# Moving the first two expert tiles' up products into the dense layer's tail, column tiles for the last logits, and paired ninth query groups

### What is the reference?

```python
# linear attention: batch 8, 8 heads, 576 rows each, head width 64
def phi(x):                                   # w_phi: 64 x 128
    proj = x @ w_phi
    proj = proj - np.max(np.abs(proj), axis=-1, keepdims=True)
    return np.concatenate([np.exp(proj), np.exp(-proj)], axis=-1)
q_p, k_p = phi(q), phi(k)
kv = np.einsum('bhsf,bhsd->bhfd', k_p, v)
z = np.sum(k_p, axis=2)
num = np.einsum('bhsf,bhfd->bhsd', q_p, kv)
den = np.einsum('bhsf,bhf->bhs', q_p, z)[..., None] + 1e-06
x = (num / den).transpose(0, 2, 1, 3).reshape(4608, 512)

# dense layer: 512 -> 2048 -> 512
h = x @ w_in
x = (h * np.cos(h)) @ w_out

# eight experts, 512 -> 1024 -> 512, each row goes to one
logits = x @ w_gate + modality_bias[modality_id]
e_idx = np.argmax(logits, axis=1)
probs = softmax(logits)
for e in range(8):
    mask = e_idx == e
    h = np.maximum(x[mask] @ w1[e], 0.0)
    out[mask] = gate_w[mask, None] * (h @ w2[e])   # gate_w: the row's own probability
```

### What does the change do?

In attention, the ninth group of 64 query rows of head 0 and that of head 1 now run side by side as one pair of column tiles, so that neither is computed twice; the unused quarter of that place in the accumulator is set to 1 once, and ScalarE copies the turned rows in three pieces (128x512 and two of 64x64) instead of one. In the dense layer's last block, the rows of expert tile 0 are transposed ahead of the last output products; after these come half of tile 0's up products, the last block's transposes, the other half, the transposes of tile 1's rows, the logits as pairs of 64-column tiles, and tile 1's up products. The expert stage then begins with the last block's counting, tile 0's hidden values and its down products; the lists are turned one tile later than before, the plan is made after tile 1's hidden values instead of after tile 0's, and the rows of tile 3 are fetched and transposed later, behind tile 1's down products. PSUM and SBUF places are shared accordingly. The down products and the transposes of the hidden values are the lines of before, put into functions (`down_products`, `transpose_hidden`).

```diff
             def attend_pe(pe):
                 pe.wait_ge(consts, 4)
+                pe.wait_ge(num_cleared, 1)
...
-                        for h in range(2):
-                            for g in range(GROUPS):
-                                for s in range(2):
-                                    for u in range(2):
-                                        at = h * SEQ + min(g * P + u * DH, SEQ - DH)
-                                        ins = nc.tensor.matmul(num_rows[u * DH:(u + 1) * DH, h, g, :],
-                                                               eq[mpar][:, s, at:at + DH], kvs[mpar][:, 2 * h + s, :],
-                                                               start=(s == 0), stop=(s == 1))
+                        two_tiles = [((h, g, 0), (h, g, 1)) for h in range(2) for g in range(GROUPS - 1)]
+
+                        two_tiles.append(((0, GROUPS - 1, 0), (1, GROUPS - 1, 1)))
+                        for tiles in two_tiles:
+                            for s in range(2):
+                                for h, g, u in tiles:
+                                    at = h * SEQ + min(g * P + u * DH, SEQ - DH)
+                                    ins = nc.tensor.matmul(num_rows[u * DH:(u + 1) * DH, h, g, :],
+                                                           eq[mpar][:, s, at:at + DH], kvs[mpar][:, 2 * h + s, :],
+                                                           start=(s == 0), stop=(s == 1))
                         ins.then_inc(num_done, 1)
...
-                        nc.scalar.activation(xo[par_was][:, :], x_turned[:, 0:SEQ], ACT.Copy).then_inc(xo_done, 1)
+                        full = (GROUPS - 1) * P
+                        nc.scalar.activation(xo[par_was][:, 0:full], x_turned[:, 0:full], ACT.Copy)
+                        for h in range(2):
+                            on = slice(h * DH, (h + 1) * DH)
+                            ins = nc.scalar.activation(xo[par_was][on, full:SEQ],
+                                                       x_turned[on, full + h * DH:full + (h + 1) * DH], ACT.Copy)
+                        ins.then_inc(xo_done, 1)
...
+                nc.vector.memset(num_rows[:, :, GROUPS - 1, :], 1.0).then_inc(num_cleared, 1)
...
+            r_hi, r_lo = (x_lo[0][:, n, :].rearrange("p (c r) -> p c r", r=P) for n in range(2))
+            likely = [likely_rows[:, n, :] for n in range(2)]
+            hid = place[:, DM:DM + FE]
...
+            ps_r, ps_hid = ps_h[0], ps_h[1:3]
+            tail_banks = [ps_t] + ps_y[1:BT]
...
+                    pool.wait_ge(rT_done, 1)
+                    pool.wait_ge(likely_done, 1)
+                    nc.gpsimd.indirect_dma_start(rows[0], None, x2_dram,
+                                                 bass.IndirectOffsetOnAxis(ap=fetch[:, 2:3], axis=0),
+                                                 bounds_check=pool.to_reg(ROWS - 1), oob_is_err=False).then_inc(fetched[0], 16)
...
                         if not split:
                             outputs(i, FT - 2)
+                            transpose_rows(0)
                             outputs(i, FT - 1, last=True)
 
+                    def transpose_rows(t):
+                        if t == 0:
+                            pe.wait_ge(g_done, FT * (NBLK - 1) + FT - 3)
+                        pe.wait_ge(fetched[t], 16)
+                        wait(pe, rlo_done, t)
+                        for c in range(KD):
+                            ins = nc.tensor.transpose(ps_r[:, c * P:(c + 1) * P], rows[t][:, c * P:(c + 1) * P], ident[:, :])
+                        ins.then_inc(rT_done, 1)
+
+                    def up_products(t, chunks):
+                        if chunks[0] == 0:
+                            for ready in w_ready:
+                                pe.wait_ge(ready, 4 * PARTS)
+                            pe.wait_ge(rlo_done, t + 1)
+                            wait(pe, relu_act, t)
+                            wait(pe, relu_dve, t)
+                        for c in chunks:
+                            for n, (x, s) in enumerate(((r_hi, 0), (r_hi, 1), (r_lo, 0))):
+                                for h in range(2):
+                                    ins = nc.tensor.matmul(ps_hid[h][:, :], x[:, c, :], w_all[:, 0, 2 * c + h, s, :],
+                                                           start=(c == 0 and n == 0), stop=(c == KD - 1 and n == 2))
+                        if chunks[-1] == KD - 1:
+                            ins.then_inc(up_done, 1)
 
                     step(LAST, False, True, True, part="begin")
                     pe.sem_inc(x2T_done, KD)
@@ -981,22 +1036,27 @@
                     pe.sem_inc(logits_turned, 1)
                     blocks(pe, body)
 
-                    banks = [ps_t] + ps_h
+                    pe.wait_ge(g_done, FT * NBLK)
+                    up_products(0, range(0, KD // 2))
                     pe.wait_ge(placed, NBLK)
-                    pe.wait_ge(g_done, FT * NBLK)
-                    for j in range(BT):
-                        pe.wait_ge((x2_act, x2_dve)[j % 2], 2 * (NBLK - 1) + j // 2 + 1)
-                        for c in range(KD):
-                            ins = nc.tensor.transpose(banks[c][:, j * P:(j + 1) * P], x2[:, j, c * P:(c + 1) * P], ident[:, :])
-                            if j == BT - 1:
-                                ins.then_inc(x2T_done, 1)
+                    for done in (x2_act, x2_dve):
+                        pe.wait_ge(done, 2 * NBLK)
+                    for c in range(KD):
+                        for j in range(BT):
+                            ins = nc.tensor.transpose(tail_banks[c][:, j * P:(j + 1) * P], x2[:, j, c * P:(c + 1) * P], ident[:, :])
+                        ins.then_inc(x2T_done, 1)
+                    up_products(0, range(KD // 2, KD))
+                    transpose_rows(1)
                     for done in (tail_act, tail_dve):
                         pe.wait_ge(done, KD // 2)
                     for j in range(BT):
                         for c in range(KD):
-                            ins = nc.tensor.matmul(ps_y[0][:, j * NE:(j + 1) * NE], x2T[c][:, j * P:(j + 1) * P],
-                                                   gate_w[:, c, :], start=(c == 0), stop=(c == KD - 1))
+                            for u in range(2):
+                                ins = nc.tensor.matmul(ps_y[0][u * DH:(u + 1) * DH, j * NE:(j + 1) * NE],
+                                                       x2T[c][:, j * P + u * DH:j * P + (u + 1) * DH],
+                                                       gate_w[:, c, :], start=(c == 0), stop=(c == KD - 1))
                     ins.then_inc(logits_turned, 1)
+                    up_products(1, range(KD))
...
+                    def rows_high(t):
+                        act.wait_ge(rT_done, t + 1)
+                        wait(act, up_done, t)
+                        nc.scalar.activation(r_hi[:, :, :].rearrange("p c r -> p (c r)"), ps_r[:, :], ACT.Copy).then_inc(rhi_done, 1)
+                        nc.scalar.activation(likely[t], rows[t][:, DM:WIDE], ACT.Exp).then_inc(likely_done, 1)
+
                     blocks(act, body)
+                    rows_high(0)
                     act.wait_ge(x2T_done, KD * NBLK)
                     act.wait_ge(x2_stored, 16 * NBLK)
                     for j in range(0, BT, 2):
@@ -1074,7 +1141,11 @@
                     act.wait_ge(glo_done, FT * NBLK)
                     for c in range(0, KD, 2):
                         act.wait_ge(x2T_done, KD * NBLK + c + 1)
-                        nc.scalar.activation(x2T[c][:, :], ([ps_t] + ps_h)[c][:, :], ACT.Copy).then_inc(tail_act, 1)
+                        nc.scalar.activation(x2T[c][:, :], tail_banks[c][:, :], ACT.Copy).then_inc(tail_act, 1)
+                    act.wait_ge(up_done, 1)
+                    act.wait_ge(x2_stored, 16 * (NBLK + 1))
+                    nc.scalar.activation(hid[:, 0:512], ps_hid[0][:, :], ACT.Relu).then_inc(relu_act, 1)
+                    rows_high(1)
...
+                    def rows_low(t):
+                        dve.wait_ge(rhi_done, t + 1)
+                        nc.vector.tensor_tensor(r_lo[:, :, :].rearrange("p c r -> p (c r)"), ps_r[:, :],
+                                                r_hi[:, :, :].rearrange("p c r -> p (c r)").bitcast(F32),
+                                                ALU.subtract).then_inc(rlo_done, 1)
+
                     blocks(dve, body)
+                    rows_low(0)
                     dve.wait_ge(x2T_done, KD * NBLK)
                     dve.wait_ge(x2_stored, 16 * NBLK)
                     for j in range(1, BT, 2):
@@ -1283,7 +1361,11 @@
                         cp(x2[:, j, :], ps_y[j][:, :]).then_inc(x2_dve, 1)
                     for c in range(1, KD, 2):
                         dve.wait_ge(x2T_done, KD * NBLK + c + 1)
-                        cp(x2T[c][:, :], ([ps_t] + ps_h)[c][:, :]).then_inc(tail_dve, 1)
```

(210 more changed lines are left out.)

### What did one profiled run look like?

One profiled execution on the slowest core, in us unless ns is written; L12 is line 12 of the kernel. 1 busy time (PEld: TensorE's weight loads), 2 busy tenths in 40 slices (PEclk: granted clock), 3 DMA queues, 4 the chain that ended last, 5 costly groups with the idle time before them and its releaser, 6 DMA issues. The chain is left out here.

```text
span 1663.2 us, 36700 instructions
## 1 busy us (share of the span) xinstructions
PE 1626.7 (98%) x12835; PEld 1368.6 (82%) x12836; DVE 998.3 (60%) x1902; ACT 718.8 (43%) x1648; POOL 456.0 (27%) x580
## 2 busy tenths in 40 slices
PE   7999999999999999999999999998999999999996
PEld 6988989778888888888888888887788888888885
DVE  4666666577777777877777777765533223323331
ACT  6878888644444444444444444332211111111111
POOL 2323233342423333232423233301211212212121
PEclk9999999999999999999999999999999999999999
DMA  5555555354545353553535353323521151107500
GB/s 174 189 203 174 196 193 177 135 203 169 188 136 194 135 187 134 155 174 133 189 133 196 133 191 140 105 105 114 197 84 38 46 221 58 45 33 276 209 31 18
DMA packets 82834, 241.63 MB, mean 145 GB/s; under 512 B 16065, under 2 KB 16450, under 8 KB 77392
## 3 DMA queue, kind: packets, MB, share of 16 engines
q1 hardware_dynamic: 72400, 212.29, 36.6%
q0 software_dynamic: 10368, 28.53, 5.2%
HBM read 144.28 MB, written 98.65 MB: 146 GB/s over the span
## 5 line engine op out<-in xcount | busy, mean ns | idle before, releaser
L941 PE MATMUL ps_y<-weights,g_hi 128*128 128x512 f32 x1152 | 355.6, 390 | 4.1 <-DVE g_lo L1227 4.1
L824 POOL TENSOR_TENSOR e_split<-e_split 128x512 fp32r<-128x512 f32 x128 | 165.0, 1289 | 452.6 <-ACT e_split L1057 452.6
L941 PEld LDWEIGHTS ps_y<-weights,g_hi 128*128 128x128 f32 x1152 | 215.6, 188 | 51.6 <-DVE g_lo L1227 7.3
L1051 ACT ACTIVATE angle<-angle,half_pi 128x512 f32<-128x512 f32 x144 | 104.4, 725 | 305.4 <-DVE angle L1247 305.4
L941 PE MATMUL ps_y<-weights,g_lo 128*128 128x512 f32 x576 | 224.3, 389 | 0.0
L925 PE MATMUL ps_h<-x_hi,weights 128*128 128x512 f32 x640 | 213.4, 394 | 0.0
L1538 PE MATMUL ps_out<-weights,t_hi 128*128 (+1 forms) x624 | 196.6, 396 | 2.0 <-DVE t_lo L1723 2.0
L925 PE MATMUL ps_h<-x_odd,weights 128*128 128x512 f32 x768 | 187.5, 393 | 0.0
L1522 PE MATMUL ps_hid<-weights,r_hi 128*128 (+1 forms) x624 | 172.4, 398 | 2.0 <-DVE r_lo L1694 1.5
L925 PEld LDWEIGHTS ps_h<-x_odd,weights 128*128 128x128 f32 x768 | 142.4, 188 | 29.0
L1235 DVE TENSOR_SCALAR turns<-turns 128x512 f32<-128x512 f32 x144 | 75.2, 523 | 142.1 <-ACT turns L1035 133.9
(11 more groups left out here) (218 smaller groups left out, 2970.4 us busy)
## 6 DMA issues: line engine op xcount, KB each, us to landing
expert_weights_split<-e_split SPq DMA_DIRECT2D x128, 512.0 KB, 2.7
weights<-expert_weights_split SPq DMA_DIRECT2D x40, 1024.0 KB, 6.4
e_split<-in_moe_w SPq DMA_DIRECT2D x128, 256.0 KB, 2.7
vv<-in_v_pad SPq DMA_DIRECT2D x32, 640.0 KB, 4.4
place<-in_qk_t SPq DMA_DIRECT2D x16, 576.0 KB, 5.8
qk<-in_qk_t SPq DMA_DIRECT2D x16, 576.0 KB, 6.1
x_transposed<-room POOLq DMA_DIRECT2D x32, 288.0 KB, 5.1
x_rows<-place SPq DMA_DIRECT2D x9, 1024.0 KB, 5.8
```

Of the source, the lines that this page charges most:

```text
L824: nc.gpsimd.tensor_tensor(e_split[f % 2][:, 1, :], e_split[f % 2][:, 1, :].bitcast(F32), e_split[f % 2][:, 0, :].bitcast(F32), ALU.subtrac ...
L941: ins = nc.tensor.matmul(ps_y[j][:, :], x, wout_s[:, f, s, :], start=(f == 0 and n == 0), stop=(f == FT - 1 and n == 2))
L1051: nc.scalar.activation(angle[f % 2][:, :], angle[f % 2][:, :], ACT.Sin, bias=half_pi[:, 0:1], scale=-1.0).then_inc(cos_done, 1)
```

### How long did it take before?

| | us |
|---|---|
| median of 3 runs | 1664.37 |
| lowest, highest | 1663.49, 1665.06 |
| the profiled execution | 1664.86 |
| its span | 1663.2 |
| TensorE matmuls (PE) busy | 1626.7 (98%) |
| VectorE (DVE) busy | 998.3 (60%) |
| ScalarE (ACT) busy | 718.8 (43%) |
| GpSimd (POOL) busy | 456.0 (27%) |

### What was expected?

TensorE was taken to bound both changed places, attention and the passage from dense layer to expert stage. 1664.4 - 7.5 (attention) - 7.5 (passage: 10 less about 2.5 of waiting) = 1649.4 us, range 1645 to 1655.

### Did it help?

About level: a run takes 0.45% less time than it did.

| | before | after |
|---|---|---|
| median of 5 runs, us | 1665.02 | 1656.65 |
| lowest to highest, us | 1663.49 to 1666.54 | 1655.53 to 1658.14 |
| the profiled execution, us | 1664.86 | 1655.53 |
| its span, us | 1663.2 | 1653.9 |

The ratio of after to before is 0.9955, with a 95% interval of 0.9945 to 0.9966: faster by 8.4 us between the medians (7.5 us by the ratio), clear of 0.2%, but 7.25 us slower than forecast and 1.65 us above the range.

A forecast was written before the change was run, and what follows sets the result against it.

The forecast's parts named there:

- the join's gain: Between dense layer and expert stage: 10 us less, about 2.5 us of it lost waiting for tile 3's rows, net 7.5.
- Attention, forecast at 7.5 us: Numerators of a head pair: four of forty products go, 0.255 us times 32 pairs, 8 us, of which 7.5 kept.
- two more copies for a pair: Attention, ScalarE: its spare 43 us over some 25 pairs, 1.7 us each, should hold two small extra copies per pair.
- The join up to the first down products: From the end of the dense products to the first down products: 31 us become 20.5, 10 us less.
- the 20.5 us that had been laid end to end: Same stretch, summed: up products 11, block transposes 2, logits 2.1, other transposes 1.5, counting 1.4, waits for split hidden values 2.5.
- The half clock: Counting and first up products (7.90 us instead of 5.50): up products filling the waits should keep TensorE's clock up.
- The logits: Between dense layer and expert stage: the logits shrink from 4.6 us to about 2.
- What was given back: Start of the expert stage: TensorE expected to wait about 2.5 us for tile 3's rows.
- the chain: Expert stage: list, slots and fetch of tile 3 follow VectorE's plan; TensorE waits about 2.5 us for the rows.
- The prediction's way to a slower time: Later plan delays second expert's weights and tile 3's rows, ScalarE's copies enter attention's path: 5 us lost, 1669 us; slower 0.02.

The follow-up runs named there:

- the join alone: Changed kernel with attention put back as before, so only the passage from dense layer to expert stage is changed: 1664.47 us, ratio 0.9998.

### Why the prediction missed: attention held, the join's gain went into one wait

**The main cause.** The change gained 8.4 us (7.5 by the ratio, 0.9955) instead of the forecast 15, and what it gained comes from attention. With the attention part alone the kernel took 1657.07 us, 6.9 less than before (ratio 0.9956); with the join alone it took 1664.47 us, no different from before (0.9998, interval 0.9989 to 1.0008). The join's gain was real and was lost again between the down products of tile 1 and those of tile 2: TensorE waited 7.01 us there for the rows of tile 3, the fourth tile, which were being fetched beside bulk loads of weights, and ran at a lower clock behind the wait.

**Attention, forecast at 7.5 us: right.** The step was a tenth off the numerators of each pair of heads, on an engine that was busy for all of a window of 240 us. The pair's period fell by 0.23 us, from 9.50 to 9.27, which is 7.4 us for 32 pairs, and 6.9 in the timed runs. That ScalarE could bear two more copies for a pair held too: it was busy for 208 us of those 240, and TensorE never waited in them.

**The join up to the first down products, forecast at 10 us less: right.** From the end of the dense products to the first down products it took 19.67 us instead of 30.7, 11.05 less, against the 20.5 us that had been laid end to end. The half clock disappeared, as forecast: before, the granted clock was 0.50 while experts were counted, which is 1.2 GHz, and the first up products behind it took 7.90 us; with up products among the waits it stayed at 1.00, 2.4 GHz, up to the late wait. The logits shrank from 4.6 us to 1.96. The Trainium skill, "TensorEngine Tiling (Array Packing)", section Overview, says under Theoretical Speedup that a dimension of at most 64 gives up to twice the rate. The traces agree: before, the instructions of full width started every 0.11 us while the clock was full, which makes 3.5 us for 32, and the 64 narrow ones take 1.96, which is 1.8 times as fast.

**What was given back, forecast at 2.5 us: this is the step that failed.** The prediction had named the chain: the lists, the slots and the fetch of tile 3's rows now stand behind VectorE's plan, and TensorE waits for those rows. It sized the wait at about 2.5 us without a row for it, and put nothing in for other transfers beside the fetch or for a lower clock behind the wait. The plan also releases eight loads of 1 MB of the second expert's weights; two of them had been issued when the gather was, the first 0.84 us before it. The DMA engines were busy for 0.97 of the following 7 us, and the gather took 7.4 us to land. TensorE waited 7.01 us, its granted clock fell (0.66 over the wait and 0.73 behind it), and the next up products took 6.90 us instead of 5.73. From tile 1's down products to tile 2's it took 22.7 us instead of 12.3: 10.4 us lost, against the 11.05 gained up to tile 0's down products and 0.3 more up to tile 1's, less the 0.4 us that the transposes moved in front of the last dense products take there. What is left by the traces, about half a us, is too small for the timed runs of the join alone (0.9998) to show.

**What the wait is made of.** With the weights' loads held until the rows had landed, the gather took 3.4 us, the wait fell to 2.95 us, the up products to 5.83, and the kernel took 1652.77 us. Some 4 us of the wait, and a us of slow products behind it, were the sharing of the DMA engines; the 2.95 us left, from the late plan and the gather's own 3.4 us, are close to the 2.5 of the prediction, which gave no working for it. With VectorE making the slots before the plan, the gather was issued 3.0 us earlier relative to the down products, with no load of weights in flight, TensorE's matmuls no longer waited for the rows, and the kernel took 1649.49 us, which is where the forecast (1649.4) had been. The agreement of the totals does not make the forecast right, since that kernel is another one. The Trainium skill, "DMA: Bandwidth & Descriptors", section Queues, rings and completion order, says that each DMA engine goes round-robin between the queue rows that have work, a packet at a time. The runs show the sharing, 7.4 us instead of 3.4, and not the turns: of the two loads ahead of the gather the second, issued 0.3 us before it, landed at 1187.0, and the gather at 1187.2, so that no run here tells taking turns from going in the order of issue.

**What was feared and did not happen.** The prediction's way to a slower time was that the later plan holds back the second expert's weights, and that ScalarE's extra copies come onto attention's path. Neither did. In the whole expert stage the profile puts 0.3 us of TensorE's waits down to weights, no more in the kernel that started their loads 5.7 us later against tile 1's down products, and in the 240 us of attention that were read TensorE never waited.

**Why the kernel before did not show it.** The same gather stood beside the same loads there and took 8.8 us. It was issued 10.2 us before TensorE began the down products of tile 1, and landed 1.1 us before it was asked for. The contention was hidden by the lead, and the change took the lead away: the gather went from 10.2 us ahead of those products to 5.3 us behind their start. The prediction counted the order of the chain but did not use how long that gather took in the trace before, where 8.8 us could be read.

**The range and the chances.** Faster by more than 0.2% was right. The range, 1645 to 1655 us, was too narrow for a sum with a term that no row carried: the give-back was an estimate, and it missed by 7.9 us. The landing times of these gathers before, 3.4 us for the median and 8.8 for the one of tile 3, would have told most of it: with the difference of 5.4 us on top of the 2.5 the give-back is an estimated 7.9 us, and the forecast 1664.4 - 7.5 - 10 + 7.9 = 1654.8 us, with the cost of the lower clock still to come.

**What stays open.** In the kernel with the slots first, tile 2's down products still come 14.2 us after tile 1's, not 12.3. About 0.5 us of that are the transposes of tile 3's rows, which in the kernel before ran ahead of tile 1's down products. Another 0.90 us stand in front of the up products of tile 3, where the profile names no releaser. For at least 0.49 of them the low part of these rows was not there yet: VectorE finished it at 1184.40, and TensorE had been idle since 1183.91. In the kernel before, that split ran beside tile 1's down products. What held TensorE for the rest is open. Of the 10.4 us lost in the changed kernel, 7.01 are the wait, about 2.6 the slow products and transposes (1.17, 0.88 and 0.51), and most of the other 0.9 is the same set of transposes in its new place.

### What carries over to other kernels?

When a change makes a chain earlier, look at every transfer that the chain will ask for: how long it takes in the trace as it is, what else is in flight beside it, and by how much it precedes its use now. A gather that lands in 8.8 us and is never waited for has its price hidden, and moving its user or its issue shows it. A bulk load that is not needed for long should be started behind the small transfer that is needed next, and a small computation that releases a transfer should stand ahead of a long one that does not.

### What did the runs show of the hardware that was not expected?

A gather of 128 rows of about 2 KB took 3.4 and 3.5 us to land with no load of weights in flight, and 7.4 and 8.8 us beside loads of 1 MB, while the DMA engines moved 385 and 359 GB/s. That a wait of 7.01 us lowered TensorE's clock was no surprise; that one of 2.95 us left the transposes behind it at half speed (1.12 and 1.91 us instead of 0.60 and 1.03) was (granted clock 0.50 in the 3.0 us behind the wait, which is 1.2 GHz), though the up products that came next lost only 0.1 us. The profiled executions also differ at their start: the first numerators began at 20.79 us in the changed kernel, and at 23.45, 22.76, 22.77, 23.60 and 23.40 us in the kernel before and in the four experiments, whose code up to there is the same but for attention's own edit. So 2.7 us of the 9.3 us between the two spans lie there, and belong to no part of the change that the runs could tell.
